# Second down-projection by channels: weights stationary, 512 tokens moving, output transposed by VectorE

## The edit

For all blocks but the last, the second down-projection takes 128 x 128 pieces of the weights as stationary and moves the block's 512 tokens. Its result has channels on partitions. VectorE transposes it in squares of 32 x 32 from PSUM to SBUF, one bank of `OP` at a time, and the blocks are put in place by the store: eight DMAs per block, each in pieces of 32 floats. The factor 1/6 moves into the activation. The last block stays as it was, without the factor in its copy. `g2_hi` and `g2_lo` move in SBUF, since the filler tiles before and behind them go.

```diff
-                    sp.wait_ge(o_copied, t - 1)
-                    rows = tokens_of(out, t - 2, m).rearrange("(i p) c -> p i c", p=P)
-                    sp.dma_start(rows, o_tok[:, 0:m, :]).then_inc(out_stored, 16)
+                    rows = tokens_of(out, t - 2, m).rearrange("(a q) (h b r) -> h b q a r", q=32, h=CT, b=4)
+                    at = o_blocks[:, :, 0:m * P].rearrange("p h (a r) -> p h a r", r=32)
+                    for c in range(CT):
+                        sp.wait_ge(o_copied, CT * (t - 2) + c + 1)
+                        for b in range(4):
+                            sp.dma_start(rows[c, b], at[32 * b:32 * (b + 1), c]).then_inc(out_stored, 16)
...
+                for d in range(CT):
+                    if j == 0 and exists(blk - 1):
+                        pe.wait_ge(o_copied, CT * (blk - 1) + d + 1)
+                    cols = slice(d * P, (d + 1) * P)
+                    done = split_product(OP[:, d, 0:w], wd2_hi[:, j, cols], wd2_lo[:, j, cols],
+                                         g2_hi[:, j % 4, 0:w], g2_lo[:, j % 4, 0:w], j == 0, j == J - 1)
+                    if d == 0 and j == J - 1:
+                        done.then_inc(o_half_made, 1)
+                done.then_inc(d2_done, 1)
+
+            def down2_by_tokens(blk, j):
...
-                        down2(*x)
+                        if isinstance(x[0], int) and x[0] == NB - 1:
+                            down2_by_tokens(*x)
+                        else:
+                            down2(*x)
...
-                nc.scalar.activation(R[:, j % 2, 0:w], h2(blk, j), ACT.Relu, bias=3.0).then_inc(r_done, 1)
+                nc.scalar.activation(R[:, j % 2, 0:w], h2(blk, j), ACT.Relu, bias=0.5, scale=1.0 / 6.0)\
+                   .then_inc(r_done, 1)
...
-                nc.scalar.activation(o_tok[:, 0:m, :].rearrange("p i c -> p (i c)"),
-                                     OP[:].rearrange("p a b -> p (a b)")[:, 0:m * C], ACT.Copy, scale=1.0 / 6.0)\
-                   .then_inc(o_copied, 1)
...
-                nc.vector.scalar_tensor_tensor(R[:, j % 2, 0:w], R[:, j % 2, 0:w], 6.0, h2(blk, j),
+                nc.vector.scalar_tensor_tensor(R[:, j % 2, 0:w], R[:, j % 2, 0:w], 1.0, h2(blk, j),
                                                ALU.min, ALU.mult).then_inc(g2_done, 1)
...
+            def out_transpose(blk):
+                w = width(blk)
+                if isinstance(blk, int) and blk == NB - 1:
+                    return
+                for c in range(CT):
+                    if c == 0:
+                        dve.wait_ge(o_half_made, blk + 1)
+                        if exists(blk - 1):
+                            dve.wait_ge(out_stored, 128 * blk)
+                    else:
+                        wait_chunk(dve, d2_done, (blk, J - 1))
+                    nc.vector.transpose(o_blocks[:, c, 0:w], OP[:, c, 0:w]).then_inc(o_copied, 1)
...
                         quotient_hi(*x)
                         product(*x)
                         rest(*x)
+                    if j == OUT_SLOT and exists(t - 2):
+                        out_transpose(t - 2)
                     if exists(t):
                         horner_2(t, j)
                         horner_1(t, j)
```

More of the change, by code:

```diff
@@ L132, in attention_ffn_ffn @@
         o_tok = sb("o_tok", [P, BT, C], fp32)
+        o_blocks = o_tok[:].rearrange("p i c -> p (i c)").rearrange("p (h w) -> p h w", w=W)
         inverse_sum = small[:, 36:38]
@@ L146, in attention_ffn_ffn @@
         R = sb("R", [P, 2, W], fp32)
-        sb("g2_offset", [P, 16], fp32)
         g2_hi, g2_lo = (sb(f"g2_{x}", [P, 4, W], f32r) for x in ("hi", "lo"))
-        sb("up_to_next_2_kb", [P, 496], fp32)
         T = sb("T", [P, 2, W], fp32)
@@ L196, in attention_ffn_ffn @@
         yT_hi_done, yT_lo_done = map(sem, ("yT_hi_done", "yT_lo_done"))
-        o_copied, out_stored = map(sem, ("o_copied", "out_stored"))
+        o_half_made, o_copied, out_stored = map(sem, ("o_half_made", "o_copied", "out_stored"))
         last_lo_done, last_d2_done, last_copied_0, last_copied_1 = map(
@@ L359, in _ @@
             sp.dma_start(rows[:, 0:2, :], o_tok[:, 0:2, :]).then_inc(out_stored, 16)
-            sp.wait_ge(out_stored, 16 * (NB + 1))
+            sp.wait_ge(out_stored, 128 * (NB - 1) + 32)
         @block.gpsimd
@@ L585, in down2 @@
                 w = width(blk)
+                wait_chunk(pe, g2_lo_done, (blk, j))
+                if isinstance(blk, int) and blk == 0:
+                    if j == 0:
+                        pe.wait_ge(fold_lo, CT * len(PIECES))
+                    if j % 2 == 0:
+                        pe.wait_ge(wd2_lo_done, j // 2 + 1)
+                for d in range(CT):
[9 more added lines that the diff above has]
+                w = width(blk)
                 if last_chunk(blk, j):
@@ L589, in down2 @@
                 if j == 0:
[L590 to L595, removed]
+                    pe.wait_ge(o_copied, CT * blk)
                 for i in range(w // P):
@@ L773, in step @@
                         root_squared(*x)
-                    if j == OUT_SLOT and exists(t - 2):
-                        out_copy(t - 2)
                     if exists(t):
@@ L790, in _ @@
             every_step(act, step)
-            act.wait_ge(out_stored, 16 * (NB - 1))
+            act.wait_ge(out_stored, 128 * (NB - 1))
             act.wait_ge(last_d2_done, 1)
-            nc.scalar.activation(o_tok[:, 0:2, :].rearrange("p i c -> p (i c)"), OP[:, 0, :], ACT.Copy,
-                                 scale=1.0 / 6.0).then_inc(last_copied_0, 1)
+            nc.scalar.activation(o_tok[:, 0:2, :].rearrange("p i c -> p (i c)"), OP[:, 0, :], ACT.Copy)\
+              .then_inc(last_copied_0, 1)
             rows = tokens_of(out, NB - 1, BT).rearrange("(i p) c -> p i c", p=P)
@@ L964, in _ @@
             every_step(dve, step)
-            dve.wait_ge(out_stored, 16 * (NB - 1))
+            dve.wait_ge(out_stored, 128 * (NB - 1))
             dve.wait_ge(last_d2_done, 2)
-            nc.vector.tensor_scalar(o_tok[:, 2:4, :].rearrange("p i c -> p (i c)"), OP[:, 1, :], 1.0 / 6.0, None,
-                                    ALU.mult).then_inc(last_copied_1, 1)
+            nc.vector.tensor_copy(o_tok[:, 2:4, :].rearrange("p i c -> p (i c)"), OP[:, 1, :])\
+              .then_inc(last_copied_1, 1)
 _INS = ['q', 'k', 'v', 'tau', 'moe_w_in', 'moe_w_out', 'moe_a', 'moe_b', 'moe2_w_in', 'moe2_w_out']
```

## The computation

```python
qn, kn = q / (norm(q, axis=1) + 1e-6), k / (norm(k, axis=1) + 1e-6)
a = softmax(kn.T @ qn / tau)                 # 256 x 256
x = v @ a                                    # 6016 x 256
h = x @ w_in                                 # 256 x 2048
x = ((a0 + a1*h + a2*h**2 + a3*h**3) / (1 + |b0|*|h| + |b1|*h**2 + 1e-6)) @ w_out
h = x @ w_in2
out = (h * clip(h + 3, 0, 6) / 6) @ w_out2   # the last product is what changes
```

## Baseline

| | |
|---|---|
| median of 3 runs | 1136.52 us (1136.41 to 1136.76) |
| the profiled execution | 1137.52 us, span 1135.7 us |
| TensorE busy, share of the chain that ended last | 98%, 91% |
| VectorE, ScalarE, GpSimd busy | 78%, 77%, 69% |
| granted TensorE clock, mean | 0.995 |
| second down-projection (L600, L602, L604) | 3 x 748 matmuls recorded, 128x256, mean 281 ns |
| first up-projection (L444) | 384 matmuls, 128x512, mean 396 ns |
| ScalarE's copy of the output (L748), 193 to 1030 us | 10, mean 987 ns |
| store of a block, 512 KB in one DMA | 2.8 us to landing |

### Profiler output for the unedited kernel

The page is one execution under the profiler, slowest core; times in us unless marked ns, Lnnn a source line. Parts: engine busy times, 40 slices in busy tenths (PEclk is TensorE's granted clock), DMA queues, the critical chain, the costliest instruction groups (busy, mean ns, idle before and its releaser), DMA issues.

```text
span 1135.7 us, 17913 instructions
## 1 busy us (share of the span) xinstructions
PE 1111.2 (98%) x6012; PEld 968.4 (85%) x6012; DVE 889.9 (78%) x1264; ACT 878.8 (77%) x1479; POOL 781.0 (69%) x625
## 2 busy tenths in 40 slices
PE   9988799999999999999999999999999999999998
PEld 8877588888888888888888888888888888888887
DVE  6699999987887887887887788787788788787722
ACT  6698888877877877877787787887787787787643
POOL 0278888776776776676676676677677677666643
PEclk9999899999999999999999999999999999999999
DMA  9931010010010010010010010010001000000000
GB/s 347 288 129 20 0 20 1 15 19 2 20 19 1 20 19 2 1 38 1 1 38 1 2 38 1 1 31 8 2 19 19 1 20 1 1 20 1 1 19 19
DMA packets 65729, 34.21 MB, mean 30 GB/s; under 512 B 47718, under 2 KB 58982, under 8 KB 65638
## 3 DMA queue, kind: packets, MB, share of 16 engines
q1 hardware_dynamic: 65072, 32.52, 10.1%
q10 hardware_dynamic: 566, 0.52, 0.1%
HBM read 26.87 MB, written 6.16 MB: 29 GB/s over the span
## 4 chain that ended last, share of the span: by engine, by line
PE 91%; DVE 5%; ACT 1%; issue 1%; DMA 0%; POOL 0%; SPq 0%; DVEq 0%; ACTq 0%
PE H L444 15%; PE H L445 14%; PE H L446 14%; PE OP L604 8%; PE OP L600 8%; PE OP L602 8%; PE YP L445 7%; PE YP L446 7%; PE YP L444 7%; PE OP L477 3%; DVE SQ L917 1%; DVE H L902 1%; DVE g_hi L910 1%; DVE T L895 1%; DMA qk<-in_k 0%
## 5 line engine op out<-in xcount | busy, mean ns | idle before, releaser
L398 POOL TENSOR_TENSOR SQ<-SQ,AB 128x512 f32<-128x512 f32 (+1 forms) x192 | 247.0, 1286 | 269.5 <-ACT SQ L700 269.3
L412 POOL TENSOR_TENSOR g_lo<-R,g_hi 128x512 fp32r<-128x512 f32 (+1 forms) x191 | 243.7, 1276 | 28.7 <-ACT g_hi L731 28.7
L404 POOL TENSOR_TENSOR g_lo<-SQ,Y 128x512 fp32r<-128x512 f32 (+1 forms) x192 | 244.9, 1275 | 6.2 <-DVE SQ L925 6.2
L698 ACT ACTIVATE AB<-H,absb 128x512 f32<-128x512 f32 (+1 forms) x192 | 130.4, 679 | 147.9 <-PE H L446 146.8
L600 PE MATMUL OP<-wd_hi,g_hi 128*128 128x256 f32 x748 | 210.0, 281 | 0.0
L604 PE MATMUL OP<-wd_hi,g_lo 128*128 128x256 f32 x748 | 210.0, 281 | 0.0
L602 PE MATMUL OP<-wd_lo,g_hi 128*128 128x256 f32 x748 | 209.8, 280 | 0.0
L895 DVE TENSOR_TENSOR T<-T,H 128x512 f32<-128x512 f32 (+1 forms) x192 | 129.3, 674 | 100.8 <-ACT T L706 100.8
L910 DVE SCALAR_TENSOR_TENSOR g_hi<-H,coef,Y 128x512 fp32r<-128x512 f32 (+1 forms) x192 | 141.7, 738 | 60.4 <-ACT Y L719 59.0
L444 PE MATMUL H<-vT_hi,wf_hi 128*128 128x512 f32 (+1 forms) x384 | 151.9, 396 | 13.6 <-DVE wf_lo L882 7.8
L917 DVE SCALAR_TENSOR_TENSOR SQ<-SQ,g_hi 128x512 f32<-128x512 f32 (+1 forms) x192 | 156.1, 813 | 6.6
(11 more groups left out here) (98 smaller groups left out, 2218.1 us busy)
## 6 DMA issues: line engine op xcount, KB each, us to landing
qk<-in_q SPq DMA_DIRECT2D x22, 256.0 KB, 5.4
qk<-in_k SPq DMA_DIRECT2D x22, 256.0 KB, 6.2
v_blocks<-in_v SPq DMA_DIRECT2D x88, 64.0 KB, 2.4
out<-o_tok SPq DMA_DIRECT2D x10, 512.0 KB, 2.8
wd_raw<-in_moe_w_out SPq DMA_DIRECT2D x8, 512.0 KB, 8.8
w_raw_a<-in_moe_w_in SPq DMA_DIRECT2D x2, 1024.0 KB, 11.6
wu_raw<-in_moe_w_in SPq DMA_DIRECT2D x4, 512.0 KB, 5.9
qk<-in_q SPq DMA_DIRECT2D x3, 128.0 KB, 2.8
```

What stands on the lines that cost most here:

```text
L398: nc.gpsimd.tensor_tensor(SQ[:, j % 4, 0:w], SQ[:, j % 4, 0:w], AB[:, j % 2, 0:w], ALU.add)\
L404: nc.gpsimd.tensor_tensor(g1_lo[:, j % 4, 0:w], SQ[:, j % 4, 0:w], Y[:, j % 2, 0:w], ALU.mult)\
L412: nc.gpsimd.tensor_tensor(g2_lo[:, j % 4, 0:w], R[:, j % 2, 0:w], g2_hi[:, j % 4, 0:w].bitcast(fp32), ALU.subtract).then_inc(g2_lo_done, 1)
```

## Timing with the edit

New time over old: 0.9894, so faster.

The changed kernel takes 1124.87 us (median of 5 runs, 1124.4 to 1125.17) against 1136.76 us (5 runs): a ratio of 0.9894, 95% interval 0.9879 to 0.9908, or 11.9 us. The profiled executions differ a little more, 1135.7 - 1122.6 = 13.1 us of span; that of the kernel before was one of its longer ones, 1137.52 us.

What follows compares the result with a forecast made beforehand. The prediction took TensorE, by the spacing of its matmul starts, to bound the kernel. It summed 1136.5 - 14 (closer starts) + 1 (waits for transposes) = 1123.5 us, range 1121 to 1129.

Steps and rivals of the forecast that it cites:

- TensorE bounds the kernel, and what counts is the distance of its starts: Whole kernel: TensorE busy 98% of the span, 91% of the chain of waits; spacing of matmul starts counts, not 281 or 390 ns.
- Six 512-column matmuls at the pace of the first down-projection save 0.05 us per slot, and the group behind them another 0.03: Second down-projection goes from 1.41 to 1.36 us per chunk; the up-projection behind it loses its slower start, 0.03 us more.
- Eleven of twelve blocks, 176 slots, 14 us: Steady loop: 0.08 us saved in each of 176 chunks, 14 us, all on the path; 9 us without the up-projection's part.
- 0 to 0.3 us of wait per block for the transposes, some 1 us in all: Block ends: two VectorE transposes of about 0.705 us each, slack about 0.4 us each, allowed some 1 us of TensorE wait.
- The way to 1140 us: Block ends: transposes from PSUM far slower than 0.705 us, TensorE waiting over 1.5 us at ten ends, H released late; slower: 0.03.

## Looking back

### Why the prediction was right in its time and incomplete in its cause

The forecast was 1123.5 us, 1121 to 1129; measured were 1124.87 us. The time falls because TensorE, which bounds the kernel, starts its matmuls closer together: 154 slots with all four groups of matmuls take 5.44 us for 5.52, and three shorter slots shrink about as much. It does so only because two things in the diff came together, matmuls of 512 columns and a g2 that is no longer offset by 64 bytes, and the prediction named one of them. The combinations, median times and the usual slot:

| second down-projection of the first eleven blocks | g2 offset by 64 bytes | g2 without offset |
|---|---|---|
| 128 tokens stationary, 256 columns moving | 1136.8 us, 5.52 | 1141.7 us, 5.54 |
| weights stationary, 512 tokens moving | 1136.2 us, 5.52 | 1124.9 us, 5.44 |
| weights stationary, tokens moving in halves, 256 and 256 | 1144.1 us, 5.53 | 1145.7 us, 5.54 |

Some 4.5 us of the last row is the 384-token block, cut there into pieces of 192 columns. By the slots, the gain hangs on the width of 512 columns and not on the exchange of the two operands: without the offset, 256 columns give 5.54 us whichever of the two is stationary.

- **"TensorE bounds the kernel, and what counts is the distance of its starts": right.** After the change it is busy 98% of the span and waits for nothing from 193 to 1030 us. A matmul's own duration, 281 or 390 ns, would have told nothing, as they overlap.
- **"Six 512-column matmuls at the pace of the first down-projection save 0.05 us per slot, and the group behind them another 0.03": right in size, but not from the shape alone.** Measured were 1.41 to 1.36 and 1.39 to 1.36 us. The step that failed took the pace of one 512-column product over to another and left out where the moving tensor lies. With the new matmuls kept and only the two filler tiles around g2 put back, the kernel took 1136.17 us, the group 1.39 us and the slot 5.52. With g2 offset by 64 bytes the form gains 0.6 to 0.9 us, which is not clear of the noise (ratio 0.9993, 0.9984 to 1.0003), and without the offset 1141.74 - 1124.87 = 16.9 us. The forecast of the time came out right by luck in this term, since the diff took the tiles out too.
- **The place isn't the gain either.** Taking the two tiles out of the kernel before made it slower, 1141.74 us. It is the offset of g2 that counts, not what lies behind it: with g2 and all that follows moved by 2 KB the changed kernel took 1124.82 us, and with g2 moved by 1 KB 1124.73 us.
- **"Eleven of twelve blocks, 176 slots, 14 us": off in its terms.** The 384-token block lost some 0.5 us (4.83 us per slot before, 4.87 after), and that came from the filler tiles: with them put back its slots were at 4.83 us again. The last block, unchanged in its matmuls, lost 0.4 us since it still holds g2 stationary and now without the offset; with the tiles put back its slots too were at 2.80 us again. Against that stand two stalls at the turn of the loop, 1.3 us together, that are gone. By the traces it is 12.5 us from the slots, 1.3 from the stalls, less 0.4 in the last block and 0.3 behind the last matmul, 13.1 us; by the medians it is 11.9.
- **"0 to 0.3 us of wait per block for the transposes, some 1 us in all": none.** The pair took 1.31 us and ended 0.5 us before TensorE wrote the second bank again, and TensorE waited for neither. With the new matmuls but ScalarE's copy and one DMA per block the kernel took 1124.25 us; with the old matmuls but the transposes and eight DMAs it took 1137.30 against 1136.84 us. The differences from the changed kernel and from the one before, 0.6 and 0.5 us, are within the spread of the runs: neither gain nor loss of the output path is seen.
- **The way to 1140 us, transposes out of PSUM far slower than those out of SBUF, didn't come**: 678 ns against 704.

An explanation that fits the two traces, a fixed cost of each matmul, fell too. 0.08 us for six matmuls fewer is 13.3 ns each. But with 24 matmuls and g2 offset the slot was 5.52 us, and with 30 and g2 without offset, each 512-column one cut in two, it was 5.54 us, not 5.52. A fixed cost per matmul doesn't give these.

What stays open is why 64 bytes cost. It is neither a wait nor the clock: with the filler tiles put back TensorE waited for nothing from 193 to 1030 us either, at a granted clock of 1.00 as without them. Nor does the offset cost with narrower matmuls: with 384 columns moving the slot took 4.83 us with it and 4.87 without, with 256 columns 5.53 and 5.54. The runs show that the slot has 5.44 us only where neither narrow matmuls nor the 64-byte offset are in it, 5.47 us with one product of three cut in halves, and 5.52 to 5.54 us with all of them narrow, with the offset, or with both. Why they don't add up, and why the groups behind are slowed with them, no run here tells.

The Trainium skill, page "TensorE: Matmul & The Clock Gate", section "Back-to-back issue gap", has N / 2.4 + 2.5 ns as the warm, isolated gap, about 216 ns at 512 columns, and about 131 ns for a sustained stream of weight loads and matmuls at that width. The trace agrees with neither for these fp32r products: 226.7 ns at the best and 231.7 ns (1.39 us / 6) behind a disturbed group, at a granted clock of 1.00 in this stretch, the 2.4 GHz level.

### What to carry to other kernels

Where TensorE is the bound, read the distance of starts per group, and watch the group behind the changed one too: here a third of the gain stood there. A diff that changes a matmul's shape and a tensor's place makes two changes; time the four combinations before you say which one paid. A padding tile that gained 4.9 us while a tensor was stationary cost 11.3 us here once the tensor moved in matmuls of 512 columns.

### What the runs showed of the hardware

- A 64-byte offset of the moving fp32r tensor costs 0.08 us per slot of 24 matmuls, 11.3 us of the kernel, where six of them move 512 columns from it; one of 1 KB or 2 KB costs nothing. With 384 columns moving the same 64 bytes gain 0.04 us per slot (4.87 to 4.83), and with the same tensor stationary and 256 columns moving 4.9 us of the kernel (1141.7 to 1136.8). The Trainium skill, page "SBUF — State Buffer", section "Operand start alignment", asks that an operand start at a multiple of its element size and says of it: "This is about legality, not speed". The trace agrees with that division: both places are multiples of the 4 bytes of an element, and their times differ.
- A slowed group hands its pace on. With g2 moving at the offset, it takes two 512-column groups, 1.39 and 1.38 us, until the third is back at 1.36 us. Behind a group of 256-column matmuls it takes one, at 1.39 us. Where only one product of three is cut and a 512-column matmul comes last, the group behind is at 1.36 or 1.37 us.
- Pieces of 192 columns lose much more than pieces of 256: in blocks of 384 tokens cut into pieces of 192, the slot grew by 0.28 us, against 0.10 for 512 cut into 256.
- At the turn of the program's loop, TensorE's slot is 0.2 to 0.8 us longer in the five kernels with 30 matmuls per slot, at both turns of each, with issue as the only wait seen there; in none of the six kernels with 24 or 26 is it longer.
